# Interleaved routing, a held-back weight split, earlier scatters and constants off VectorE in an attention, expert and MLP kernel

### What does this kernel compute?

```python
def _attn_ref(q, k, v, alpha):                    # (2, 8, 768, 48) each
    state = np.zeros((B, H, D, D))
    for t in range(S):
        state = alpha[:, :, t, :, None] * state + np.einsum('bhd,bhe->bhde', k[:, :, t], v[:, :, t])
        y[:, :, t] = np.einsum('bhd,bhde->bhe', q[:, :, t], state)
    return y

def _moe_ref(x, w_gate, w1, w2, capacity):        # x (1536, 384), w1 (8, 384, 1024), w2 (8, 1024, 384)
    logits = x @ w_gate
    expert_idx = np.argmax(logits, axis=1)
    probs = np.exp(logits - logits.max(-1, keepdims=True))
    probs /= probs.sum(-1, keepdims=True) + 1e-09
    gate_w = probs[np.arange(N), expert_idx]
    for i in range(N):                            # the first `capacity` tokens of each expert, in order
        e = expert_idx[i]
        if counts[e] < capacity:
            disp[e, counts[e]] = x[i]; pos[i] = counts[e]; counts[e] += 1; keep[i] = True
    h = np.maximum(np.einsum('ecd,edf->ecf', disp, w1), 0.0)
    y = np.einsum('ecf,efd->ecd', h, w2)
    return np.where(keep[:, None], gate_w[:, None] * y[expert_idx, pos], 0)

def _moe2_ref(x, w_in, w_out):                    # w_in (384, 2048), w_out (2048, 384)
    h = x @ w_in
    return (h * np.clip(h + 3.0, 0.0, 6.0) / 6.0) @ w_out

def reference(...):
    attn_out = _attn_ref(q, k, v, alpha)
    x = attn_out.transpose(0, 2, 1, 3).reshape(B * S, H * D)
    return _moe2_ref(_moe_ref(x, ...), ...)
```

### What was edited?

- Routing: `choose`, `weigh` and `place_tokens` become one function `route`, which takes up to three parts (one to be weighed, one placed, one chosen) and interleaves their steps. Slots are counted by a key `e * SLOTS - E * SLOTS` and a minimum, so that `first_slot` is not computed; for a part of one tile compare and multiply are one instruction. Parts move: part 1 is chosen at the start of round 9 and no longer inside the scans of tile 11, and the state update of round 9 is put ahead of the mask of tile 10. Part 4 is weighed and placed after the last round, and the correction of its late slot comes after part 5 is chosen.
- Weight splits of expert 0: the low part of piece 0 moves from round 11 to round 10; that of piece 1 moves from ahead of part 5's routing to behind the low parts of expert 0's rows.
- Scatters: tiles 0 and 1 are scattered in round 9 and tiles 2 and 3 in round 10, between GpSimd's keys and queries; the other ones keep their place.
- Constants: `alpha` comes padded with ones from DRAM, so `a_in` needs no memset; the causal mask is an iota on GpSimd and a Relu on ScalarE, `turner` is copied on ScalarE from `ident`, and `tri` is made in round 2.
- TensorE: `last_logits` follows one filler instead of three, two fillers stand behind `last_rows`, all three chunks of `late_rows` of tile 10 come before the ranks of part 5, four fillers instead of five stand behind the counts, and in round 11 the ranks of part 3 come first.

```diff
-        if i < 3:
-            sp.wait_ge(a_padded, i + 1)
         for j in range(1 if i == 0 else 2):
-            sp.dma_start(heads(a_in[i % 3], j), alpha[j, :, i, :])\
+
+            n = HB if i < 3 else D
+            sp.dma_start(a_in[i % 3][j * HB:j * HB + n, :], alpha[j, 0:n, i, :])\
                 .then_inc(a_loaded[i % 3], 16)
         if i < 3:
-            sp.wait_ge(qk_padded, i + 1)
+            sp.wait_ge(qk_padded[i], 1)
...
-    sp.wait_ge(gate_padded, 1)
+    sp.wait_ge(const_step, 3)
...
-    pool.memset(qk_in[0], 0.0).then_inc(qk_padded, 1)
+    pool.memset(qk_in[0], 0.0).then_inc(qk_padded[0], 1)
+    pool.memset(ident[:, :], 0.0).then_inc(const_step, 1)
     pool.memset(ones[:, :], 1.0)
-    pool.memset(zrow, 0.0).then_inc(fill_ready, 1)
-    pool.memset(qk_in[1], 0.0).then_inc(qk_padded, 1)
-    pool.memset(ident[:, :], 0.0)
-    pool.memset(causal, 0.0)
-    pool.memset(turner, 0.0).then_inc(const_step, 1)
-    pool.memset(qk_in[2], 0.0).then_inc(qk_padded, 1)
     pool.wait_ge(const_step, 1)
     pool.affine_select(out=ident[:, :], in_=ident[:, :], compare_op=ALU.not_equal, fill=1.0,
                        base=0, pattern=[[-1, P]], channel_multiplier=1).then_inc(const_ready, 1)
-    cz = causal.rearrange("p (h t) -> p h t", t=P)
-    pool.affine_select(out=cz, in_=cz, compare_op=ALU.is_gt, fill=1.0, base=0,
-                       pattern=[[0, NPAIR], [-1, P]], channel_multiplier=1).then_inc(const_ready, 1)
-    tz = turner[:, :, 0:BW]
-    pool.affine_select(out=tz, in_=tz, compare_op=ALU.not_equal, fill=1.0, base=0,
-                       pattern=[[0, NPAIR], [-1, BW]], channel_multiplier=1).then_inc(gate_padded, 1)
-    pool.memset(tri[:, :], 0.0).then_inc(const_step, 1)
-    pool.iota(desc.rearrange("p (t e) -> p t e", e=E), pattern=[[0, NT], [-1, E]], base=E,
+    pool.memset(zrow, 0.0).then_inc(fill_ready, 1)
+    pool.iota(causal.rearrange("p (h t) -> p h t", t=P), pattern=[[0, NPAIR], [1, P]], base=1,
+              channel_multiplier=-1, allow_small_or_imprecise_dtypes=True).then_inc(const_step, 1)
+    pool.memset(turner, 0.0).then_inc(const_step, 1)
+    pool.memset(qk_in[2], 0.0).then_inc(qk_padded[2], 1)
+    pool.iota(key.rearrange("p (t e) -> p t e", e=E), pattern=[[0, NT], [SLOTS, E]], base=-E * SLOTS,
...
+    def scatter(i):
+        if i < LATE[0]:
+            pool.wait_ge(x_gated, i + 1)
+            source = x_rows[:, i, :]
+        else:
+            pool.wait_ge(late_gated, i - LATE[0] + 1)
+            source = x_late[i - LATE[0]]
+        pool.indirect_dma_start(
+            out=slots_x, out_offset=bass.IndirectOffsetOnAxis(ap=slot[:, i:i + 1], axis=0),
+            in_=source, in_offset=None,
+            bounds_check=E * SLOTS - 1, oob_is_err=False)\
+            .then_inc(late_scattered if i >= LATE[0] else scattered, 16)
+
     keys_and_queries(1)
     pool.iota(slot_numbers, pattern=[[1, ER]], base=0, channel_multiplier=0, allow_small_or_imprecise_dtypes=True)\
         .then_inc(const_ready, 1)
     for i in range(2, NT):
         keys_and_queries(i)
-    pool.wait_ge(zeroed, 16 * (E + 1))
+        if i == 2:
+            pool.memset(tri[:, :], 0.0).then_inc(const_step, 1)
+            pool.wait_ge(const_step, 4)
+            pool.affine_select(out=tri[:, :], in_=tri[:, :], compare_op=ALU.is_ge, fill=1.0, base=0,
+                               pattern=[[-1, P]], channel_multiplier=1).then_inc(const_ready, 1)
+        if i == 9:
+
+            pool.wait_ge(zeroed, 16 * (E + 1))
+            pool.wait_ge(slots_ready, 1)
+            scatter(0)
+            scatter(1)
+        if i == 10:
+            scatter(2)
+            scatter(3)
     for part, (a, b) in enumerate(PARTS):
         pool.wait_ge(slots_ready, part + 1)
-        for i in range(a, b):
-            if i < LATE[0]:
-                pool.wait_ge(x_gated, i + 1)
-                source = x_rows[:, i, :]
-            else:
-                pool.wait_ge(late_gated, i - LATE[0] + 1)
-                source = x_late[i - LATE[0]]
-            pool.indirect_dma_start(
-                out=slots_x, out_offset=bass.IndirectOffsetOnAxis(ap=slot[:, i:i + 1], axis=0),
-                in_=source, in_offset=None,
-                bounds_check=E * SLOTS - 1, oob_is_err=False)\
-                .then_inc(late_scattered if i >= LATE[0] else scattered, 16)
-
+        for i in range(max(a, 4), b):
+            scatter(i)
...
-    act.wait_ge(a_padded, 1)
-    act.dma_start(heads(a_in[0], 1), alpha[1, :, 0, :]).then_inc(a_loaded[0], 16)
-    act.wait_ge(qk_padded, 1)
+    act.dma_start(a_in[0][HB:2 * HB, :], alpha[1, :, 0, :]).then_inc(a_loaded[0], 16)
+    act.wait_ge(qk_padded[0], 1)
...
+    act.wait_ge(const_step, 2)
+    act.activation(causal, causal, ACT.Relu).then_inc(causal_ready, 1)
+    act.wait_ge(const_ready, 1)
+    act.wait_ge(const_step, 3)
+    act.activation(turner[0:BW, :, 0:BW], ident[0:BW, 0:BW].rearrange("p (o c) -> p o c", o=1)
+                   .broadcast_to([BW, NPAIR, BW]), ACT.Copy).then_inc(turner_ready, 1)
...
+    gate_rows(4, (LATE[0],))
     copy_x(NT - 1)
-    gate_rows(4, (LATE[0],))
...
-        if between is not None:
-            choose(between)
...
+    def route(weighed=None, placed=None, chosen=None):
+
+        w, p, c = (None if part is None else PARTS[part] for part in (weighed, placed, chosen))
+        if c:
+            a, b = c
+            one = b - a == 1
+            dve.wait_ge(lg_copied, b)
+            if b < NT:
+                c_step = step(dve.tensor_reduce(by_tile(lg, a, b), by_pairs[:, a * NPAIR * E:b * NPAIR * E]
+                                                .rearrange("p (t h e) -> p t e h", h=NPAIR, e=E), AX.X, ALU.add))
+        if p:
+            dve.wait_ge(ranks_done, placed + 1)
+            dve.wait_ge(onehot_ready, placed + 1)
+            dve.tensor_tensor(sub[:, p[0] * E:p[1] * E], rank_at[placed][:, 0:(p[1] - p[0]) * E],
+                              onehot[:, p[0] * E:p[1] * E], ALU.mult).then_inc(ranks_read, 1)
+        if w:
+            dve.wait_ge(exp_done, weighed + 1)
+            w_step = step(dve.tensor_reduce(den[:, w[0]:w[1]], by_tile(eq, *w), AX.X, ALU.add))
+        if c:
+            if b < NT:
+                dve.wait_ge(dve_step, c_step)
+            c_step = step(dve.tensor_reduce(top[:, a:b], by_tile(lg, a, b), AX.X, ALU.max))
+        if p:
+            dve.wait_ge(ranks_read, placed + 1)
+            p_step = step(dve.tensor_reduce(rank[:, p[0]:p[1]], by_tile(sub, *p), AX.X, ALU.add))
+        if w:
+            dve.wait_ge(dve_step, w_step)
+            w_step = step(dve.tensor_scalar(den[:, w[0]:w[1]], den[:, w[0]:w[1]], 1e-9, None, ALU.add))
+        if c:
+            dve.wait_ge(dve_step, c_step)
+            if one:
+                c_step = step(dve.scalar_tensor_tensor(out=ranked[:, a * E:b * E], in0=lg[:, a * E:b * E],
+                                                       scalar=top[:, a:b], in1=key[:, a * E:b * E],
+                                                       op0=ALU.is_ge, op1=ALU.mult))
+            else:
+                link(dve.tensor_tensor(by_tile(ranked, a, b), by_tile(lg, a, b), wide(top, a, b), ALU.is_ge))
+                c_step = step(dve.tensor_tensor(by_tile(ranked, a, b), by_tile(ranked, a, b), by_tile(key, a, b),
+                                                ALU.mult))
+        if p:
+            dve.wait_ge(dve_step, p_step)
+            dve.tensor_scalar(over[:, p[0]:p[1]], rank[:, p[0]:p[1]], float(cap), float(E * SLOTS),
+                              ALU.is_ge, ALU.mult)
+            p_step = step(dve.tensor_tensor(place[:, p[0]:p[1]], rank[:, p[0]:p[1]], best[:, p[0]:p[1]], ALU.add))
+        if w:
+            dve.wait_ge(dve_step, w_step)
+            dve.reciprocal(gate[:, w[0]:w[1]], den[:, w[0]:w[1]]).then_inc(gates_ready, 1)
+        if c:
+            dve.wait_ge(dve_step, c_step)
+            c_step = step(dve.tensor_reduce(best[:, a:b], by_tile(ranked, a, b), AX.X, ALU.min))
+        if p:
+            dve.wait_ge(dve_step, p_step)
+            if p[0] < LATE[0]:
+                dve.scalar_tensor_tensor(out=slot[:, p[0]:p[1]], in0=place[:, p[0]:p[1]], scalar=float(E * SLOTS),
+                                         in1=over[:, p[0]:p[1]], op0=ALU.add, op1=ALU.max).then_inc(slots_ready, 1)
+            else:
+                dve.scalar_tensor_tensor(out=place[:, p[0]:p[1]], in0=place[:, p[0]:p[1]], scalar=float(E * SLOTS),
+                                         in1=over[:, p[0]:p[1]], op0=ALU.add, op1=ALU.max).then_inc(late_placed, 1)
+        if c:
+            dve.wait_ge(dve_step, c_step)
+            dve.tensor_tensor(by_tile(onehot[:, :], a, b), by_tile(key, a, b), wide(best, a, b), ALU.is_equal)\
+                .then_inc(onehot_ready, 1)
+            dve.tensor_tensor(by_tile(eq, a, b), by_tile(lg, a, b), wide(top, a, b), ALU.subtract)\
+                .then_inc(shifted_logits, 1)
...
-    pad(0)
-    dve.memset(inverse_at_start, 0.0)
```

(114 more changed lines are left out.)

### What did one profiled run look like?

One profiled execution on the slowest core, in us unless ns is written; L12 is line 12 of the kernel. 1 busy time (PEld: TensorE's weight loads), 2 busy tenths in 40 slices (PEclk: granted clock), 3 DMA queues, 4 the chain that ended last, 5 costly groups with the idle time before them and its releaser, 6 DMA issues.

```text
span 432.3 us, 7960 instructions
## 1 busy us (share of the span) xinstructions
PE 413.6 (96%) x3094; PEld 380.6 (88%) x3094; DVE 251.8 (58%) x455; ACT 204.1 (47%) x371; POOL 71.6 (17%) x82
## 2 busy tenths in 40 slices
PE   7799798799999999999999999999999999999995
PEld 4588687689999999999998999898999998999895
DVE  8999998878776676676773554323423332433330
ACT  3355667347556555665753553325333324333231
POOL 7444337500000000000005600003000003000003
PEclk9999999689999999999999999999999999999999
DMA  7999972376885765865785000001000001000001
GB/s 149 273 314 336 313 226 99 131 264 216 278 261 154 245 206 195 255 185 189 237 257 193 0 2 0 0 2 73 2 0 2 0 0 75 0 2 0 2 0 76
DMA packets 35544, 56.30 MB, mean 130 GB/s; under 512 B 4813, under 2 KB 23232, under 8 KB 35509
## 3 DMA queue, kind: packets, MB, share of 16 engines
q1 hardware_dynamic: 33397, 50.84, 38.0%
q0 software_dynamic: 1920, 4.68, 2.9%
q10 hardware_dynamic: 192, 0.30, 0.3%
HBM read 44.04 MB, written 11.81 MB: 129 GB/s over the span
## 4 chain that ended last, share of the span: by engine, by line
PE 80%; DVE 7%; issue 4%; POOL 3%; DMA 3%; ACT 1%; SPq 1%; DVEq 0%; POOLq 0%
PE bank L1317 12%; PE bank L1318 12%; PE bank L1316 12%; PE bank L1460 7%; PE bank L1458 7%; PE bank L1459 7%; PE bank L1337 4%; PE bank L1339 4%; PE bank L1338 4%; DVE w_lo L936 2%; DMA arena<-slots_x 2%; DVE arena L854 1%; DVE bwd L830 1%; PE bank L1177 1%; DMA arena<-qk 1%
## 5 line engine op out<-in xcount | busy, mean ns | idle before, releaser
L1116 DVE SCALAR_TENSOR_TENSOR arena<-arena,bank 128x512 f32<-128x512 f32 x48 | 33.0, 687 | 87.6 <-ACT arena L797 87.5
L936 DVE TENSOR_TENSOR w_lo<-raw,w_hi 128x1536 fp32r<-128x1536 f32 x40 | 70.3, 1757 | 19.3 <-ACT w_hi L719 19.3
L797 ACT ACTIVATE arena<-bank,bias 128x512 f32<-128x512 f32 x48 | 33.0, 688 | 75.9 <-PE bank L1318 75.8
L1460 PE MATMUL bank<-w_hi,hid_lo 128*128 128x384 f32 x192 | 64.7, 337 | 0.0
L1458 PE MATMUL bank<-w_hi,hid_hi 128*128 128x384 f32 x192 | 64.6, 337 | 0.0
L1459 PE MATMUL bank<-w_lo,hid_hi 128*128 128x384 f32 x192 | 64.5, 336 | 0.0
L1317 PE MATMUL bank<-x_lo,w_hi 128*128 128x512 f32 x144 | 56.9, 395 | 0.0
L1318 PE MATMUL bank<-x_hi,w_lo 128*128 128x512 f32 x144 | 56.6, 393 | 0.0
L1316 PE MATMUL bank<-x_hi,w_hi 128*128 128x512 f32 x144 | 56.4, 391 | 0.0
L1316 PE MATMUL bank<-xt_hi,w_hi 128*128 128x232 f32 x192 | 54.6, 284 | 0.1
L1337 PE MATMUL bank<-hid_hi,w_hi 128*128 128x232 f32 x192 | 53.3, 278 | 0.2 <-DVE hid_lo L1044 0.2
(11 more groups left out here) (145 smaller groups left out, 766.1 us busy)
## 6 DMA issues: line engine op xcount, KB each, us to landing
raw<-w SPq DMA_DIRECT2D x32, 768.0 KB, 4.7
arena<-qk SPq DMA_DIRECT2D x22, 192.0 KB, 5.1
slots_x<-arena SPq DMA_DIRECT2D x8, 384.0 KB, 6.8
raw<-w_in SPq DMA_DIRECT2D x4, 768.0 KB, 4.3
raw<-w_out SPq DMA_DIRECT2D x4, 768.0 KB, 5.4
arena<-slots_x SPq DMA_DIRECT2D x7, 384.0 KB, 4.9
arena<-v SPq DMA_DIRECT2D x12, 192.0 KB, 5.9
out<-arena SPq DMA_DIRECT2D x1, 2304.0 KB, 15.5
```

The lines of the kernel that those rows point to most:

```text
L936: dve.tensor_tensor(w_lo[w][:, n, :], raw[:, n, :], w_hi[w][:, n, :].bitcast(F32), ALU.subtract)\
L1460: last = pe.matmul(bank_, h_lo, hi, start=False, stop=(f == FM - 1))
```

### How fast was the old version?

| what | value |
|---|---|
| median of 3 runs | 433.65 us (432.55 to 433.68) |
| profiled execution: its own time / its span | 434.1 / 432.3 us |
| TensorE busy | 413.6 us (96%) |
| VectorE, ScalarE, GpSimd busy | 251.8, 204.1, 71.6 us |
| mean granted TensorE clock | 0.987 |
| stretch 0 to 18.8 us (the first rounds fill): TensorE, VectorE busy | 12.76, 16.60 us |
| stretch 18.8 to 41 us (22.2 us): TensorE, VectorE busy | 22.09, 21.55 us |
| stretch 41 to 67.5 us (26.5 us): TensorE, VectorE busy | 22.51, 25.36 us |
| stretch 67.5 to 91.4 us (23.9 us): TensorE, VectorE busy, granted clock | 20.72, 18.11 us, 0.79 |
| stretch 91.4 to 114.2 us (22.8 us): TensorE, VectorE busy | 22.45, 19.51 us |

### Faster or slower?

Change in run time: +0.51%.

| | kernel before | changed kernel |
|---|---|---|
| median of 6 runs | 433.66 us (432.55 to 434.88) | 435.93 us (434.8 to 436.2) |
| ratio to before, 95% interval | 1 | 1.0051 (1.0037 to 1.0064) |
| profiled execution: its own time / its span | 434.1 / 432.3 us | 434.8 / 432.9 us |
| TensorE, VectorE busy | 413.6, 251.8 us | 411.4, 250.4 us |

The change makes the kernel 0.5% slower, 2.3 us by the medians. The profiled execution of the changed kernel is the fastest of its six and that of before is above its median, so the two spans are only 0.6 us apart. Where the other 1.7 us lie is not in these two traces; the granted clock in round 7 of the third experiment bears on it.

The account below looks back on a forecast made before the run. TensorE bounds everything from about 91.4 us, so expert 0's start counts; 4.5 us from its earlier load less 1.0 for the held-back split, about 3.6 us with the start's share: 430.0 us, range 427.6 to 432.7.

Parts of the forecast that it names:

- The step that failed: Round 10: putting the state update before mask 10 costs about what freeing the scans of tile 11 gives.
- the rival: Rounds 9 and 10: scatters stretch, hold back keys and queries; split backlog idles TensorE 3 us more; 435.5 us; slower 0.06.
- The scatter branch: Before expert 0: four scatters leave the queue, 5.2 us; tile 9's waits for its gate; load moves forward some 4.5 us.
- The tail: Last rounds to expert 0's start: about 5.3 us removed from the serial chain; the scatter branch allows some 4.5 us.
- The held-back split: Expert 0's first weights: piece 1's split before piece 2's adds 1.75 us for VectorE; 1.0 us given back.
- The start: Start of the kernel: doing without memsets gives 0.5 us.

Follow-up runs that it names:

- the third experiment: The changed kernel with the low part of expert 0's piece 1 split ahead of part 5's choosing again; 434.0 us, 1.0021 of the kernel before.

### Why was the prediction wrong?

The prediction said 430.0 us, 3.6 us faster, with 0.84 on faster. The kernel became 2.3 us slower (ratio 1.0051, interval 1.0037 to 1.0064).

**The main cause** is the move of part 1's choosing (picking the experts of tiles 5 to 7) from between the two scans of tile 11 to the start of round 9. There VectorE's comparison, an instruction of 24 columns with both inputs in SBUF, meets GpSimd's scaling of tile 11's keys and queries and takes 2.73 us instead of 0.18. The mask of tile 10 starts 3.0 us later, TensorE waits 2.06 and 1.06 us, and the first part of round 10 then runs mostly at 1.2 GHz (mean granted clock 0.56 from 69.4 to 76 us). With this part alone undone the kernel took 430.71 us, 0.9963 of the kernel before and 0.9% under the changed kernel; with this part alone done to the kernel before it took 1.0046 of it (1.0024 to 1.0068), and the scores of tile 11 started 1.21 us later. The move makes the comparison long by itself; how long depends on the early scatters, as told below. Between the scans of tile 11 the choosing could not meet the scaling of that tile: GpSimd starts the keys only when the forward scan is done, and that scan came after the choosing.

**The step that failed** is the sentence that the moved state update and mask would cost round 10 about what the freed scans give. No row stood behind that sentence, and the moved choosing itself was put at nothing. The runs showed that the rounds lost 5.1 us: the scores of tile 1 start 0.81 us earlier and the mix of tile 11 starts 4.31 us later. The kernel before had the evidence in its own trace. Where the choosing stood, GpSimd was idle (4.18 us ahead of the keys of tile 11) and the comparison took 0.18 us. In round 5 the same comparison, on 40 columns, started at 43.46 us while GpSimd scaled queries from 42.73 to 43.91 us; it took 0.52 us and ended at 43.98, and the multiplication behind it, on the same 40 columns, took 0.20:

```profile
42.73 1.18 POOL L338 TENSOR_TENSOR q_dec<-arena 128x512 f32<-128x512 f32 x1
...
43.46 0.52 DVE L887 TENSOR_TENSOR arena<-arena 128x40 f32<-128x40 f32 x1
44.01 0.20 DVE L888 TENSOR_TENSOR arena<-arena 128x40 f32<-128x40 f32 x1
```

Likewise the backward scan at 60.31 us took 1.68 instead of 1.23 us beside queries that ended at 60.89.

The Trainium skill, page "SBUF — State Buffer", section "Who interferes with whom", says that a VectorE instruction with two SBUF inputs contends with a GpSimd instruction that reads SBUF, that the one issued later waits in full, and that on trn2 `tensor_reduce` never contends. One trace agrees: with the scatters put back, a comparison and a multiplication of 0.90 and 1.11 us start just after GpSimd's keys and queries have started and end within 0.05 us of their ends, and a reduction of 0.18 us runs inside the keys undisturbed. The changed kernel's trace differs on the order: the comparison started at 63.70 us, ahead of the keys (64.06) and the queries (65.19), and still ended behind both, at 66.43. There the measurement decides: starting first did not let it through.

**Scatters between the keys: the rival, underrated.** The prediction named, as the way to a slower kernel, that scatters in rounds 9 and 10 would stretch and hold back keys and queries, at 435.5 us, but gave slower only 0.06. One scatter did stretch, to 1.75 us, beside the backward scan of tile 11. The scatters do start the keys of tiles 10 and 11 late: the forward scan of tile 11 ends at 63.24 us and the keys start at 64.06. With all ten scatters put back the kernel took 0.9979 of the kernel before, 0.7% under the changed one. Removing either part gives the whole loss back or more, so their costs are not a sum: with the scatters the comparison and the multiplication behind it take 2.91 us together (2.73 and 0.18), without them 2.01 (0.90 and 1.11). The intervals of the two removals overlap (0.9937 to 0.9988 with the choosing back, 0.9956 to 1.0002 with the scatters back). What names the choosing as the main cause is that it costs time alone, too; the early scatters alone were not tried on the kernel before.

**The clock has a share in this.** The executions of the changed kernel have a mean granted clock of 0.985 to 0.992, and 31 of the kernel before one of 0.984 to 0.992; the trace of each kernel has one long stretch mostly at the lower level, in round 10 and in the tail. With the choosing put back eight of nine executions had 0.993 to 0.999 and took 429.8 to 432.0 us, and the ninth, at 0.985, took 434.7. With the scatters put back, six at 0.994 to 0.999 took 431.0 to 432.0 us and four at 0.989 to 0.991 took 433.0 to 434.5. So part of what an undone part gives back goes with a clock that stayed up. How much of it is clock and how much shorter waiting was not separated.

**The scatter branch.** The prediction had the load of expert 0's rows move forward by 4.5 us because four scatters leave the queue. It moved back by 1.95 us (83.58 to 85.53), as the tenth scatter waits for tile 9's gate, which is behind the late rounds. TensorE waits 1.2 us for this load until 89.09 us; the late rows end at 87.89, 2.1 us earlier than before. The sum had taken the 4.5 us of this branch as its gain; 4.5 less 1.0 is 3.5, and the start's 0.5 added to it would make 4.0 and not 3.6, which is small beside the miss.

**The tail was right in size, but not for the reasons given alone.** From the mix of tile 11 to the first hidden matmul of expert 0 it is 10.78 us and was 15.70: 4.9 us less, where 4.5 were forecast. Part of it is the clock, which the prediction left out: in the tail it is 1.00 now, from 80 to 91 us it was 0.56 before, and the last logits take 1.03 us instead of 1.72. TensorE's low stretch was not removed but moved: before, it followed an idle piece of 2.34 us at 77.1 us, now it follows the idle pieces of round 9. With eleven more fillers in those gaps the clock stayed up and the stretch from the scores of tile 11 to the mix of tile 10 took 3.94 us instead of 6.55; by time that kernel's ratio, 1.0028 (0.9998 to 1.0058), doesn't settle what this is worth.

**The held-back split was mis-sized.** The low part of expert 0's piece 1 is now split behind the split rows, and 1.0 us was given back for it. TensorE's wait ahead of expert 0's first outputs is 1.61 us, and the stretch from the first hidden matmul to them grew by 1.66 us (4.21 to 5.87). With the split put back the kernel took 1.0021 of the kernel before, 1.3 us less; with choosing and split put back together 0.9916 (0.9897 to 0.9935), about 3.6 us under the kernel before. That the figure is the one forecast for the whole change is luck: it is the gain of a kernel without these two parts, and its four executions had a mean granted clock of 0.993 to 0.999 against 0.982 to 0.989 in the kernel before, which the forecast did not count.

**The start** gained 0.81 us where 0.5 was forecast.

What stays open: the two profiled executions differ by 0.6 us and the medians by 2.3. Two variants (the split put back, and the eleven fillers) show in their profiled executions a fallen clock in round 7, which put the scores of tile 11 back by 1.25 us in the first; it is absent in the profiled execution of the changed kernel. That it explains the rest was not shown. Nor was it shown why the choosing moved alone costs 2.0 us by its ratio where its trace has a span 0.9 us longer. The changes to the constants, the interleaved steps and the order of the matmuls were not tried one by one.

### What carries over to other kernels?

The length of an instruction in a profile belongs to its place: before moving a small VectorE operation with two SBUF inputs, look at what GpSimd does at the new place, and put such operations where GpSimd can't be at work on SBUF tiles. Work slipped into the gaps of GpSimd isn't free either when VectorE waits for the end of what comes behind it. A saving in the tail counts only if the rounds ahead stay in time, so follow each moved part to the next mask or scores, and keep TensorE's idle pieces short on both sides of the move.

### What did the runs show of the hardware?

- A VectorE instruction can wait through two GpSimd instructions in a row. The comparison that started at 63.70 us, during a scatter (62.89 to 64.04), did not end before the keys nor between keys and queries, but at 66.43 us; with the split put back and with the fillers it took 2.72 us in the same place. A comparison that started beside the keys took 0.90 us, and the multiplication behind it, beside the queries, 1.11 us (scatters put back).
- `TENSOR_TENSOR_SCAN` waits in the same way: 1.68 us with 0.58 us of queries left in the kernel before, 2.36 us with 1.26 us left in the changed one, against 1.23 us alone. In both it ends 1.10 us after GpSimd.
- An indirect DMA issue on GpSimd that starts during such an instruction stretches as well: 2.37 us at 76.75 us of the kernel before, beside a split of 1.75 us from 76.52 us, and 1.67 us at 78.05 us of the changed kernel, beside one from 77.11 us; both end 0.85 us behind the split. With none beside them most take 0.98 us.
- The granted clock fell to the lower level after idle pieces of TensorE of 2.06 and 1.06 us close together, and stayed at the higher one when fillers cut them to 0.91 and 0.31 us. After pieces of 1.15 and 1.05 us it fell in one execution (scatters put back), and after 1.14 and 1.13 us it stayed in another (choosing moved in the kernel before). After a single wait of 1.94 to 2.02 us in round 7 it fell in two of the seven profiled executions that are used here.
